# Two places moved: the first expert's weight load to the first batch, the last block's copies one unit later

## The diff under test

The four weight tiles are issued in the first batch behind the values of its pair 2, and no longer in the last batch behind those of pair 3. The copies of the last expert block's output to `X`, on ScalarE and on VectorE, stand behind unit 1 of the MLP's first round, and no longer behind unit 0.

```diff
@@ SyncE, attention loop over b, pairs p
                     load_v(b, p)
-                    if p == PAIRS - 1:
-                        with sp.If(b > B - 2):
+                    if p == 2:
+                        with sp.If(b < 1):
                             load_expert(0, 0, 0, 2)
@@ ScalarE, MLP loop over m, units i
                     act_cosine(m, i)
-                    if i == 0:
+                    if i == 1:
                         with act.If(m < 1):
                             last_block_out()
                     if i == 1:
```

## The computation

```python
scores = scale * np.matmul(q, k.transpose(0, 1, 3, 2))
...
attn = attn / (np.sum(attn, axis=-1, keepdims=True) + 1e-09)
return np.matmul(attn, v).astype(np.float32)
...
for e in range(E):
    mask = expert_idx == e
    h = np.maximum(x[mask] @ w1[e], 0.0)
    out[mask] = gate_w[mask, None] * (h @ w2[e])
...
h = x @ w_in
g = h * np.cos(h)
return (g @ w_out).astype(np.float32)
```

## Baseline

| | |
|---|---|
| Time, median of 3 | 878.3 us |
| Profiled execution | 879.44 us, span 877.5 us |
| Granted TensorE clock, mean | 0.978 |
| PE busy | 823.3 us (94%) |
| DVE busy | 607.6 us (69%) |
| ACT busy | 481.4 us (55%) |
| PE idle before L687 (`bank<-yh,up_l`) | 2.4 us, ended by DVE `yl` L1409 |
| PE idle before L687 (`bank<-dn_h,hid`) | 4.5 us, of it 4.2 ended by DVE `hid` L1431 |
| First weight tiles of the expert issued | 135.92 to 138.05 us |

### One profiled run, no edit

One profiled execution on the slowest core, in us unless ns is written; L12 is line 12 of the kernel. 1 busy time (PEld: TensorE's weight loads), 2 busy tenths in 40 slices (PEclk: granted clock), 3 DMA queues, 4 the chain that ended last, 5 costly groups with the idle time before them and its releaser, 6 DMA issues.

```text
span 877.5 us, 15798 instructions
## 1 busy us (share of the span) xinstructions
PE 823.3 (94%) x4902; PEld 745.4 (85%) x4902; DVE 607.6 (69%) x1169; ACT 481.4 (55%) x919; POOL 75.6 (9%) x134
## 2 busy tenths in 40 slices
PE   5999999749999999999989999999999999999993
PEld 3787876439999999999988999988999988999992
DVE  6888886575555566455567777778777788777762
ACT  3557765315545545444456666676656676656651
POOL 4022112141001000000000000001000002000002
PEclk9999999959999999999999999999999999999998
DMA  6498986234444443444242122123212214121001
GB/s 138 93 221 181 193 198 184 70 109 156 129 165 163 144 129 119 139 144 144 73 145 73 49 73 71 51 63 130 72 49 71 72 48 145 48 72 59 14 0 72
DMA packets 114911, 93.67 MB, mean 107 GB/s; under 512 B 65816, under 2 KB 94488, under 8 KB 114848
## 3 DMA queue, kind: packets, MB, share of 16 engines
q1 hardware_dynamic: 109920, 78.81, 31.1%
q0 software_dynamic: 4928, 14.16, 4.9%
HBM read 83.51 MB, written 9.44 MB: 106 GB/s over the span
## 4 chain that ended last, share of the span: by engine, by line
PE 78%; DVE 7%; DMA 5%; issue 4%; ACT 3%; POOL 1%; DVEq 0%; ACTq 0%; POOLq 0%; SPq 0%
PE bank L687 23%; PE bank L689 23%; PE bank L688 23%; DMA xtok<-x_rows 3%; PE bank L585 2%; PE bank L564 2%; PE bank L638 2%; PE bank L729 1%; PE bank L573 1%; DMA x_rows<-osb 1%; PE bank L654 1%; PE bank L548 1%; ACT yh L1010 1%; DMA dn_raw<-in_moe_w_out_dram 1%; DVE row_max L1156 1%
## 5 line engine op out<-in xcount | busy, mean ns | idle before, releaser
L687 PE MATMUL bank<-yh,up_l 128*128 128x384 f32 x384 | 129.7, 338 | 2.4 <-DVE yl L1409 2.4
L689 PE MATMUL bank<-yh,up_h 128*128 128x384 f32 x384 | 130.1, 339 | 0.0
L688 PE MATMUL bank<-yl,up_h 128*128 128x384 f32 x384 | 129.4, 337 | 0.0
L687 PE MATMUL bank<-dn_h,hid 128*128 128x512 f32 x288 | 113.0, 392 | 4.5 <-DVE hid L1431 4.2
L689 PE MATMUL bank<-dn_h,hid 128*128 128x512 f32 x288 | 113.9, 395 | 0.0
L688 PE MATMUL bank<-dn_l,hid 128*128 128x512 f32 x288 | 113.7, 395 | 0.0
L1219 DVE TENSOR_TENSOR dn_l<-dn_raw,dn_h 128x512 fp32r<-128x512 f32 (+1 forms) x80 | 71.9, 900 | 53.3 <-ACT dn_h L905 53.3
L1025 ACT ACTIVATE work<-bank 128x384 f32<-128x384 f32 x96 | 47.2, 491 | 81.4 <-PE bank L689 78.4
L687 PE MATMUL bank<-xh,up_l 128*128 128x352 f32 x256 | 85.2, 333 | 1.7 <-DVE xl L1351 1.4
L1037 ACT ACTIVATE work<-work 128x384 f32<-128x384 f32 x96 | 50.4, 525 | 66.0 <-DVE work L1426 66.0
L1421 DVE TENSOR_SCALAR work<-work 128x384 f32<-128x384 f32 x96 | 34.5, 360 | 75.3 <-ACT work L1025 75.3
(11 more groups left out here) (194 smaller groups left out, 1659.1 us busy)
## 6 DMA issues: line engine op xcount, KB each, us to landing
up_raw<-in_moe_w_dram SPq DMA_DIRECT2D x32, 512.0 KB, 3.5
dn_raw<-in_moe_w_dram SPq DMA_DIRECT2D x32, 512.0 KB, 3.4
up_raw<-in_moe_w_in_dram SPq DMA_DIRECT2D x24, 512.0 KB, 3.2
dn_raw<-in_moe_w_out_dram SPq DMA_DIRECT2D x24, 512.0 KB, 3.4
qn<-in_q_dram SPq DMA_DIRECT2D x32, 144.0 KB, 2.8
kn<-in_k_dram SPq DMA_DIRECT2D x32, 144.0 KB, 3.3
xtok<-x_rows SPq DMA_DIRECT2D x4, 1152.0 KB, 7.5
x_rows<-osb POOLq DMA_DIRECT2D x8, 288.0 KB, 3.9
```

Of the source, the lines that this page charges most:

```text
L687: mm(o, w[1], x[0], start=first, stop=False, skip_group_check=True)
L688: mm(o, w[0], x[1], start=False, stop=False, skip_group_check=True)
L689: return mm(o, w[0], x[0], start=False, stop=last, skip_group_check=True)
```

## Expected

TensorE, busy 94% of the span, was taken to bound attention and the final MLP. 878.3 + 2.5 (q and k) + 1.9 (copies) + 0.6 (clock) = 883.3 us; predicted 883.0, between 879.6 and 886.5.

## Timing with the edit

Change in run time: +1.3%.

The kernel takes 889.1 us (median of 4 runs, 887.66 to 890.88), against 878.29 us for the kernel before in the same comparison. The ratio is 1.0129 with a 95% interval of 1.0106 to 1.0152: 10.8 us slower. The profiled execution took 891.53 us, with a span of 889.7, which is 12.2 us over the span of before.

What follows compares the result with a forecast made beforehand.

Steps and rivals of the forecast that it cites:

- Direction and places: Whole kernel: slower (85%), by TensorE standing for q and k in attention and for the copies at the MLP's first down projection.
- Nothing gained at the end of attention: End of attention: taking the four 512 KB weight transfers away gives back about nothing, as no delay by them was found.
- The stand for q and k: Attention, first batch: q and k land at 43 to 45 us, TensorE stands 2 to 4 us or not at all; counted 2.5.
- The clock behind that stand: Attention, behind the wait for q and k: the prediction had no term for a lowered clock here.
- The copies' direct delay: MLP, first down projection: banks free at about 464.85 us after unit 1's gate and the copies, so it starts 1.9 us later.
- The 0.6 us for the clock: MLP, behind a 2.8 us stand at the first down projection: the granted clock may fall, for which 0.6 us was added.
- The way to a faster kernel that it named: q and k in time, MLP unit 1 starting sooner, the 0.92 us wait at 463.02 gone: 877.4 us; faster overall 4%.

## Looking back

### Why the prediction was wrong

The prediction was 883.0 us, between 879.6 and 886.5, as 878.3 plus 2.5 for a stand of TensorE in attention, 1.9 for one in the MLP and 0.6 for the clock behind the latter. The kernel took 889.1 us.

The main cause of the 10.8 us is the weight load: 2 MB, issued from 33.4 us on in the first batch, go into SyncE's queue right ahead of the next batch's q and k, which TensorE needs at 41.1 us. TensorE stood 5.7 us for them, and behind the stand its granted clock was 0.50, which cost another 3 us. With only the weight load moved, the kernel took 888.48 us against 879.51, 9.0 us more. With the same four tiles issued about 12 us earlier in the same pair, where SyncE had nothing else to issue for 4 us, it took 879.9 us, within the noise of before.

- **Direction and places: right.** The prediction said slower, by a stand for q and k in the first batch and by one at the first down projection of the MLP. The two waits are in the trace, 5.7 and 3.0 us. Moved alone, the two parts cost 9.0 and 3.5 us.
- **Nothing gained at the end of attention: right.** The prediction counted nothing for the place that the weights left. In the traces the distance is 8.9 us in the first batch and 8.8 us at the last load of attention's result, and the run with the early, harmless place was no faster than before (879.9 against 879.51 us; up to 1.5 us could hide in the noise).
- **The stand for q and k, counted as 2.5 us: wrong, and this is the step that failed.** It put the last weights' landing at about 42 us and that of q and k behind them at 43 to 45, which gives a stand of 2 to 4 us, and then took 2.5 for the chance of none. The weights landed at 44.8, k at 46.8, and the stand was 5.7 us. The weights were priced with 7.0 us to landing, the longest seen for `up_raw` in the kernel before. The four tiles themselves took 3.9 to 7.3 us in their old place at the end of attention, where the DMA engines had a share of 0.68 and 0.88. Here the share was 0.94 and 1.11, with values still landing and q and k behind, and two of the tiles took 9.8 us. In addition, the issues were counted at their usual length. The two issues of k, normally 1.00 us, took 4.78 us with weights still outstanding, so the last part of k was only handed over at 42.6 us.
- **The clock behind that stand, not counted: wrong.** The prediction added 0.6 us for a lowered clock at the MLP's stand of 2.8 us, and none for the larger stand in attention. There the granted clock was 0.50 from 45 to 50 us, and the distance between the traces grew by 3.1 us behind the stand. With the stand filled by 25 unneeded matmuls the clock stayed at 1.00 though q and k came just as late. The kernel's median was then 3.1 us lower (885.41 against 888.48) and its trace 1.9 us ahead behind the stand, after a new wait of 0.80 us. This term alone is half of what the sum lacked.
- **The values of the last pair, left out.** They stand behind q and k in the same queue and have even less slack: about 0.1 us, where k had 1.3. With the stand filled, TensorE waited 0.80 us for them. With half of the weights moved (883.58 against 879.12 us), it waited 1.07 us for k and 1.20 for the values, and nothing of it was won back.
- **The copies' direct delay, counted as 1.9 us: right.** (Its own figures, 464.85 less 463.02, give 1.83.) The first down projection of the MLP moved by 2.1 us more than what stood ahead of it, and by 2.2 with the copies moved alone. The 0.6 us for the clock lies between two cases that both occurred: behind a stand of 2.8 us, in the run with the copies alone, the granted clock fell to 0.66 over 5 us and cost 1.6 us; behind one of 3.0 us, in the trace of the whole change, it did not fall.
- **The way to a faster kernel that it named** (the copies leave the way free for unit 1) did not show. In the kernel before, ScalarE is done with the copies at 459.6 us and still waits 0.42 us for TensorE before it starts unit 1, so the copies held nothing up there. The wait of 0.92 us for `hid` was replaced by one of 3.0 us for the copies.

What stays open: how the 5.7 us divide between place in the queue and full DMA engines. With the weights issued by ScalarE instead, q landed after 2.8 us and not 8.4, but three of the four tiles were issued only after it, and k still needed up to 7.5 us; the kernel's time (883.7 us) says nothing on it, since ScalarE's own issues held up its copies. With half of the weights moved, 2.3 of the 4.5 us are seen as waits and the rest is not explained.

### What to carry to other kernels

In these runs a prefetch that was moved earlier cost nothing where it had landed (31.0 us) before the next q and k were issued (34.0 us), and cost time where it had not. So look for the stretch in which the queue is silent and the DMA share low (here 21 to 27 us), not merely for an early one. When a load is added ahead of others, price all that stands behind it by its own slack, and take the landing time from a stretch that is as full as the new one will be. And count a TensorE stand of several microseconds with the slower matmuls that follow, which here was worth half as much again as the stand.

### What the runs showed of the hardware

A DMA issue is not of fixed length. SyncE's first issue of k took 3.26 us, where such an issue takes 0.46. By an estimate some 1.4 MB were outstanding in its queue then: 2.4 MB of weights and q issued from 33.39 us on, less what 229 GB/s moved until 37.78. When the weights went out on the other queue, ScalarE's first issue of 512 KB took 2.26 us, and four issues held the engine for 4.7 us. On an engine that also computes, that time comes out of its work.

The lowered clock behind a stand is not certain to come: stands of 2.4 us (before) and 2.8 us (copies alone) were followed by one, the stand of 3.0 us after the whole change was not. The stretch that follows also hides waits: behind the stand in attention the values of the last pair were in time only because TensorE was slow, and 0.80 us late once it was not.
